# Last stage with seven block products, a sine of the shifted remainder, and low parts on GpSimd

**Profiler page.** How to read it: one execution, slowest core, us unless ns; L and a number is a source line. 1 busy time by engine, 2 the same in 40 slices (tenths; PEclk the granted TensorE clock), 3 DMA queues, 4 the chain that set the end, 5 groups by cost and what they waited for, 6 DMA issues and landing times.

```text
span 1008.4 us, 14994 instructions
## 1 busy us (share of the span) xinstructions
PE 986.4 (98%) x4348; PEld 810.2 (80%) x4348; DVE 852.4 (85%) x1199; ACT 569.5 (56%) x1002; POOL 514.4 (51%) x426
## 2 busy tenths in 40 slices
PE   7799999999999999999999999999999999999998
PEld 6677888888888888777788888888888888888886
DVE  4779988787887878998888888888888888888886
ACT  5455544444444444545766666666666666566664
POOL 3006877777777777778343333333333333333333
PEclk9899999999999999999999999999999999999999
DMA  9731000000000000011100000000000000000000
GB/s 362 291 78 49 15 22 1 1 0 0 0 0 0 0 0 0 21 42 42 43 1 21 1 22 21 0 20 0 20 0 20 20 0 20 0 20 10 10 20 21
DMA packets 17905, 30.66 MB, mean 30 GB/s; under 512 B 6986, under 2 KB 13778, under 8 KB 17106
## 3 DMA queue, kind: packets, MB, share of 16 engines
q1 hardware_dynamic: 16436, 23.29, 6.7%
q0 software_dynamic: 1440, 7.02, 1.8%
HBM read 24.10 MB, written 6.21 MB: 30 GB/s over the span
## 4 chain that ended last, share of the span: by engine, by line
PE 52%; DVE 1%; ACT 0%; issue 0%; DVEq 0%; ACTq 0%
PE bank L832 26%; PE bank L917 9%; PE bank L918 8%; PE bank L919 8%; PE bank L864 0%; PE bank L866 0%; PE bank L865 0%; ACT gh L467 0%; DVE gl L669 0%; DVE gv L665 0%; DVE val L624 0%; ACT wo2h L496 0%; DVE yo L704 0%; ACT rnd L490 0%; DVE wo2l L685 0%
## 5 line engine op out<-in xcount | busy, mean ns | idle before, releaser
L287 POOL TENSOR_TENSOR sq<-sn 128x502 f32<-128x502 f32 x192 | 197.3, 1028 | 324.4 <-ACT sn L480 324.4
L669 DVE TENSOR_TENSOR gl<-gv,gh 128x502 fp32r<-128x502 f32 x192 | 201.5, 1049 | 58.3 <-ACT gh L467 55.3
L490 ACT ACTIVATE rnd<-bank 128x502 f32<-128x502 f32 x192 | 113.5, 591 | 173.5 <-PE bank L832 173.4
L273 POOL TENSOR_TENSOR al<-act_,ah 128x502 fp32r<-128x502 f32 x144 | 190.8, 1346 | 6.8 <-ACT ah L413 6.5
L268 POOL TENSOR_TENSOR act_<-gate,val 128x502 f32<-128x502 f32 x72 | 116.4, 1616 | 124.1 <-DVE val L624 123.9
L917 PE MATMUL bank<-gh,wo2h 128*128 128x502 f32 x384 | 149.9, 390 | 1.6 <-DVE gl L669 1.5
L832 PE MATMUL bank<-x1h,w2h 128*128 128x502 f32 x384 | 149.9, 390 | 0.0
L918 PE MATMUL bank<-gl,wo2h 128*128 128x502 f32 x384 | 149.7, 390 | 0.0
L413 ACT ACTIVATE ah<-act_ 128x502 fp32r<-128x502 f32 x144 | 89.5, 625 | 106.8 <-PE bank L866 68.1
L832 PE MATMUL bank<-x1l,w2h 128*128 128x502 f32 x384 | 149.6, 390 | 0.0
L919 PE MATMUL bank<-gh,wo2l 128*128 128x502 f32 x384 | 149.5, 389 | 0.0
(11 more groups left out here) (119 smaller groups left out, 1596.5 us busy)
## 6 DMA issues: line engine op xcount, KB each, us to landing
xin<-xq SPq DMA_DIRECT2D x6, 1032.0 KB, 8.0
out<-yo SPq DMA_DIRECT2D x11, 502.0 KB, 2.8
tev<-tev_d POOLq DMA_DIRECT2D x6, 756.0 KB, 9.7
wraw<-w SPq DMA_DIRECT2D x6, 512.0 KB, 6.9
todd<-todd_d POOLq DMA_DIRECT2D x3, 752.0 KB, 8.6
stage<-w SPq DMA_DIRECT2D x4, 512.0 KB, 3.6
stage<-wo SPq DMA_DIRECT2D x4, 512.0 KB, 3.9
stage<-wo SPq DMA_DIRECT2D x4, 384.0 KB, 3.8
```

Source lines behind the costliest of these rows:

```text
L273: nc.gpsimd.tensor_tensor(al[:, f % 2, s, :], act_[:, s, :], ah[:, f % 2, s, :].bitcast(F32), ALU.subtract).then_inc(a_lo, 1)
L287: nc.gpsimd.tensor_tensor(sq[:, f % 2, :], sn[:, f % 2, :], sn[:, f % 2, :], ALU.mult).then_inc(sqs, 1)
L669: nc.vector.tensor_tensor(gl[:, f % 4, :], gv[:, f % 2, :], gh[:, f % 4, :].bitcast(F32), ALU.subtract).then_inc(g_lo, 1)
```

**Starting point.**

- time, median of 3 runs: 1009.09 us (1008.86 to 1009.41)
- profiled execution, its own time: 1010.22 us
- its span in the trace: 1008.4 us
- TensorE (PE) busy: 986.4 us, 98%
- VectorE (DVE) busy: 852.4 us, 85%
- ScalarE (ACT) busy: 569.5 us, 56%
- GpSimd (POOL) busy: 514.4 us, 51%
- mean granted TensorE clock: 0.997

**Reference program.**

```python
def _attn_ref(x):                      # x: (2, 3008, 256)
    X = np.fft.fft(x, axis=1)
    X = np.fft.fft(X, axis=2)
    return X.real.astype(np.float32)

def _moe_ref(x, w_gate, w_val, w_out): # 6016 tokens, 256 wide, 1536 hidden
    gate = 1.0 / (1.0 + np.exp(-(x @ w_gate)))
    val = x @ w_val
    return (gate * val @ w_out).astype(np.float32)

def _moe2_ref(x, w_in, w_out):         # 256 wide, 2048 hidden
    h = x @ w_in
    g = h * np.cos(h)
    return (g @ w_out).astype(np.float32)
```

**Patch.** The tokens of a pair of chunks and the two 128-row halves of the input, with two hidden tiles, are treated as a 2 x 2 by 2 x 2 block product. It is computed by seven block products instead of eight, with sums of the blocks of the weights and of the tokens made beforehand. One group of work (`quad`) now is two hidden tiles by two chunks, four tiles of before; there are 48 of them (6 pairs of chunks x 8). The partial sums stay in one PSUM bank (`CHAIN`) that goes on being added to, and are copied or added into the three other banks by ScalarE and VectorE. The cosine is taken as the sine of the remainder shifted by a quarter turn, which removes the square; the rounding is done by converting to int32. The low parts of `gv` and of the token blocks are made by GpSimd. The second stage's results go to DRAM and are read back one pair of chunks at a time, and the weight sums are prepared in chunks 1 to 4 of the second stage and in the first eight quads.

The core of the diff (TensorE, then ScalarE, VectorE and GpSimd):

```diff
+        def product(bank, fp, w, x, s, start):
+            passes = ((w2_op(fp, 0, w), x2_op(s, 0, x)), (w2_op(fp, 0, w), x2_op(s, 1, x)), (w2_op(fp, 1, w), x2_op(s, 0, x)))
+            for m, (w_, x_) in enumerate(passes):
+                done = nc.tensor.matmul(bank, w_, x_, start=start and m == 0, stop=m == 2, skip_group_check=not start)
+            return done
+
+        def back(p, q, e, first):
+            g = p * QN + q
+            f, s = 2 * q + (e >= 2), e in (1, 2)
+            pe.wait_ge(g_lo, 4 * g + e + 1)
...
+            if q == 0 and e < 2:
+                if first:
+                    pe.wait_ge(y1_ev, 4 * PCH)
+                else:
+                    for done in (y2_a, y2_d):
+                        pe.wait_ge(done, 2 * p - 1 + e)
             for h in range(HALVES):
                 w = slice(h * P, h * P + P)
...
+                hi, lo = wo2[q][:, 0, f % 2, w], wo2[q][:, 1, f % 2, w]
+                nc.tensor.matmul(YC[s][h][:, 0:NC], hi, gh[:, e, :], start=q == 0 and e < 2, stop=False)
+                nc.tensor.matmul(YC[s][h][:, 0:NC], hi, gl[:, e, :], start=False, stop=False)
+                done = nc.tensor.matmul(YC[s][h][:, 0:NC], lo, gh[:, e, :], start=False, stop=q == QN - 1 and e >= 2)
+            done.then_inc(outs2, 1)
+
+        def quad(p, q, s, first, after_first=False):
...
+                pe.wait_ge(gvs, 4 * g - 3)
+            product(bank_of(q, CHAIN), q, A11, B11, s, True).then_inc(m_p1, 1)
+            old(0)
...
+                pe.wait_ge(gvs, 4 * g - 1)
+            product(bank_of(q, C12), q, S1, T1_, s, True).then_inc(m_p5, 1)
+            pe.wait_ge(p1_cp, g + 1)
+            product(bank_of(q, C11), q, A12, B21, s, False).then_inc(m_11, 1)
+            product(bank_of(q, CHAIN), q, S2, T2_, s, False).then_inc(m_v, 1)
+            old(1)
...
+            pe.wait_ge(v_p5, g + 1)
+            product(bank_of(q, CHAIN), q, S3, T3_, s, False).then_inc(m_u3, 1)
+            product(bank_of(q, C12), q, S4, B22, s, False).then_inc(m_12, 1)
+            old(3)
+            pe.wait_ge(u3_p5, g + 1)
+            product(bank_of(q, CHAIN), q, A22, T4_, s, False).then_inc(m_21, 1)
+            old(2)
```

```diff
+        def quad(p, q, s, first, last):
...
+            nc.scalar.activation(bank_of(q, C11), bank_of(q, CHAIN), ACT.Copy).then_inc(p1_cp, 1)
+            if not new:
+                back_hi(g - 1, 2)
+                sine(g - 1, 3)
+            if not first and q == 1:
+                evac_c(p - 1, 1)
+            if not last:
+                for j in HIS.get(q, ()):
+                    split_hi(p + 1, j, 1 - s)
+            if not new:
+                back_hi(g - 1, 3)
+            round_of(g, q, 0)
+            sine(g, 0)
...
+            back_hi(g, 0)
+            round_of(g, q, 1)
+            round_of(g, q, 2)
+            sine(g, 1)
+            round_of(g, q, 3)
+            sine(g, 2)
+            if not first and q == 0:
+                evac_c(p - 1, 0)
+            back_hi(g, 1)
```

```diff
+        def quad(p, q, first):
...
+                remainder(g - 1, q - 1, 3)
+                value(g - 1, q - 1, 3)
...
+            if not first and q == 1:
+                evac_c(p - 1, 1)
+            dve.wait_ge(m_p5, g + 1)
...
+            nc.vector.tensor_copy(p5[:, :], bank_of(q, C12)).then_inc(p5_cp, 1)
+            dve.wait_ge(m_v, g + 1)
+            dve.wait_ge(p5_cp, g + 1)
+            nc.vector.tensor_tensor(bank_of(q, C12), p5[:, :], bank_of(q, CHAIN), ALU.add).then_inc(v_p5, 1)
+            remainder(g, q, 0)
...
+            dve.wait_ge(m_u3, g + 1)
...
+            value(g, q, 0)
...
+            remainder(g, q, 1)
...
+            remainder(g, q, 2)
+            value(g, q, 1)
+            if not first and q == 0:
+                evac_c(p - 1, 0)
+            value(g, q, 2)
```

```diff
+        def back_lo(g, e):
+            pool.wait_ge(g_hi, 4 * g + e + 1)
+            nc.gpsimd.tensor_tensor(gl[:, e, :], gv[:, e, :], gh[:, e, :].bitcast(F32), ALU.subtract).then_inc(g_lo, 1)
...
-            nc.gpsimd.tensor_tensor(sq[:, f % 2, :], sn[:, f % 2, :], sn[:, f % 2, :], ALU.mult).then_inc(sqs, 1)
```

More of the change, by code:

```diff
@@ L37 @@
 CW = 2 * P
-NO, NH = 4, 4
-LAG1, LAG2 = 2, 4
-PART_AT = (2, 5, 8, 12)
-WARM = 20
[L42 to L45, removed]
+NO = 4
+LAG1 = 2
+QN = T2 // 2
+BLK, OPS = P, 7
+WOP = OPS * BLK
+EARLY = 4
+WARM = 20
+A11, A12, A22, S1, S2, S3, S4 = range(OPS)
+B11, B21, B22, T1_, T2_, T3_, T4_ = range(OPS)
+SUMS = {2: (0, 2), 3: (1,), 4: (3,)}
+HIS = {2: (0,), 3: (1, 2), 4: (3, 4), 5: (5,), 6: (6,)}
+LOS = {3: (0,), 4: (1,), 5: (2, 3), 6: (4, 5), 7: (6,)}
+TURN = float(np.nextafter(np.float32(2 * np.pi), np.float32(0)))
+TWO_PI = float(np.float32(2 * np.pi))
+SCALE1, SCALE2 = min(((float(a), float(np.float32(1 / (2 * np.pi * float(a))))) for a in np.float32(1) + np.arange(4096) * np.float32(2.0 ** -23)),
+                     key=lambda v: abs(v[0] * v[1] * 2 * np.pi - 1))
 def place(nc, name, at, shape, dt):
@@ L53, in place, with build @@
         return ctx.enter_context(nc.sbuf_tensor(name, shape, dt))
-def build(nc, xq, todd_in, tev_in, ident_in, dtab, w1, wo1, w2, wo2, out):
+def build(nc, xq, todd_in, tev_in, ident_in, dtab, w1, wo1, w2, wo2_in, out):
     top = ExitStack()
@@ L222, in _, with load_w2 @@
-        outs = out.rearrange("(h p) n -> p h n", p=P)
[L224 to L233, removed]
+        def load_w2(i):
+            if i > EARLY:
+                sp.wait_ge(w2_lo, i - 1)
+            elif i:
+                sp.wait_ge(w2_lo, min(i, EARLY - 1))
+            else:
+                sp.wait_ge(o1_lo, NO)
+            sp.dma_start(pre[:, slot_of(i), 0:4, :].rearrange("p a n -> p (a n)"), w2[i]).then_inc(w2_in[slot_of(i)], 16)
@@ new lines, in spill @@
+        def spill(c):
+            sp.wait_ge(y1_ev, 4 * c + 4)
+            sp.dma_start(x1_d[:, c * 4 * NC:(c + 1) * 4 * NC], xr[:, :, :].rearrange("p a n -> p (a n)")).then_inc(x_out, 16)
+        for c in range(EARLY):
+            load_w2(c)
+            spill(c)
+        load_w2(EARLY)
+        load_w2(EARLY + 1)
+        sp.wait_ge(bv, (PCH - 1) * T1)
+        sp.wait_ge(x_out, 16)
+        sp.dma_start(xr0[:, :, :].rearrange("p a n -> p (a n)"), x1_d[:, 0:4 * NC]).then_inc(x_back, 16)
+        spill(PCH - 2)
@@ new lines, in _, with store @@
+        for i in range(3):
+            load_wo2(i)
+        spill(PCH - 1)
+        sp.wait_ge(x_out, 16 * PCH)
+        reload(1)
+        for i in range(3, QN):
+            load_wo2(i)
+            if i + 3 < QN:
+                load_w2(i + 3)
+        outs = out.rearrange("(h p) n -> p h n", p=P)
+        def store(p, s):
+            for done in (y2_a, y2_d):
+                sp.wait_ge(done, 2 * p + s + 1)
+            sp.dma_start(outs[:, :, bass.ds((2 * p + s) * NC, NC)], yo[:, s, :, :]).then_inc(y_out[s], 16)
@@ L234, in _ @@
+        with sp.Fori(1, PCH - 1) as p:
+            reload(p + 1)
+            store(p - 1, 0)
+            store(p - 1, 1)
+        store(PCH - 2, 0)
+        store(PCH - 2, 1)
+        store(PCH - 1, 0)
+        for h, done in enumerate((y2_a, y2_d)):
+            sp.wait_ge(done, 2 * PCH)
             sp.dma_start(outs[:, h, (TCH - 1) * NC:TCH * NC], yo[:, 1, h, :]).then_inc(y_out[1], 16)
-        sp.wait_ge(y_out[0], 16 * (TCH // 2))
-        sp.wait_ge(y_out[1], 16 * (TCH // 2 + 1))
+        sp.wait_ge(y_out[0], 16 * PCH)
@@ L276, in _ @@
             low(0, f, f < 2)
-        with pool.Fori(1, PCH) as c:
+        with pool.Fori(1, PCH - 1) as c:
             for f in range(T1):
                 low(c, f, False)
[L282 to L286, removed]
-            nc.gpsimd.tensor_tensor(sq[:, f % 2, :], sn[:, f % 2, :], sn[:, f % 2, :], ALU.mult).then_inc(sqs, 1)
-        for f in range(T2):
-            square(0, f, f < 2)
@@ L291, in _ @@
-        with pool.Fori(1, TCH) as c:
-            for f in range(T2):
-                square(c, f, False)
+        for f in range(T1):
+            low(PCH - 1, f, False)
+            if 4 <= f < 9:
+                split_lo(0, f - 4, 0)
+        def back_lo(g, e):
[3 more added lines that the diff above has]
+            g = p * QN + q
+            if not (first and q == 0):
+                for e in range(1, 4):
+                    back_lo(g - 1, e)
+            if not last:
+                for j in SUMS.get(q, ()):
+                    if j == 0:
+                        pool.wait_ge(x_back, 16 * p + 32)
+                        pool.wait_ge(t_hi, OPS * p + OPS)
+                        pool.wait_ge(t_lo, OPS * p + OPS)
+                    elif j == 1:
+                        pool.wait_ge(t_sum, 4 * p + 5)
+                    elif j == 3:
+                        pool.wait_ge(t_sum, 4 * p + 7)
+                    combine_x(j)
+            back_lo(g, 0)
+            if first:
+                pool.wait_ge(o2_hi, q + 1)
+                nc.gpsimd.tensor_tensor(wo2[q][:, 1, :, :], stage_o[:, q % 3, :].rearrange("p (t n) -> p t n", n=D),
```

(243 more changed lines are left out.)

183 lines of the change are left out of this document (90 added, 93 removed).

**Outcome.** Faster: a run takes 0.67% less time than it did.

| | before | changed |
|---|---|---|
| time, median of 5 runs | 1009.41 us (1008.86 to 1011.58) | 1002.92 us (1001.93 to 1004.62) |
| ratio | | 0.9933 (95% interval 0.9915 to 0.995) |
| profiled execution: time, span | 1010.22, 1008.4 us | 1001.93, 1000.1 us |

The account below looks back on a forecast made before the run. The prediction took TensorE to bound the last stage: 1009 - 32 (144 matmuls fewer) + 7 (emptying output banks) + 4 (weight preparation) + 2 (small waits) = 990 us, range 979 to 1005 us.

Parts of the forecast that it names:

- TensorE bounds the last stage, and 144 matmuls fewer save 32 us.: Last stage: TensorE busy 519.07 of 520 us; a quad needs 45 matmuls instead of 48, 144 x 0.225 = 32 us less.
- Each engine's work fits under 10.1 us a quad.: Per quad: ScalarE at most 8 us, VectorE 7.4 us, GpSimd 8.2 us, each under TensorE's 10.1 us.
- The chain (sum, value, high part, rounding, sine, value, remainder, sine, value, copy, next sum) has about 0.5 us of slack in a quad.: Links through the other engines, from a quad's third product on the chain bank to the next sum: only about 0.5 us slack.
- Emptying the output banks costs 1.5 us at each of five new pairs of chunks, 7 us.: At each new pair of chunks output banks are emptied behind sine 2 while TensorE wants them: about 1.5 us, five times, 7 us.
- In the first eight quads the preparation of weights stretches the chain by some 4 us together.: First eight quads of the last stage: weight preparation lengthens the chain, adding some 4 us in total.
- Small waits of 2 us elsewhere, and a tail as long as before.: Outside the other terms: small waits add 2 us, and the tail stays about as long.
- The way to a slower kernel: the chain sets the pace at 11.2 us a quad.: Last stage: chain, not TensorE, sets 11.2 us a quad instead of 10.8, 19 us longer, 1028 us; chance of slower 0.07.

**Why the prediction was right in its direction and its gain too large.**

The forecast was 990 us (979 to 1005) and a gain of 19 us; the changed kernel took 1002.92 us and gained 6.5. The range held the time, the size did not hold.

The main cause of the outcome: seven products instead of eight do take some 32 us off TensorE, and most of that is spent again in the last stage, above all in its first pass (the first pair of chunks, 8 quads of 48), where the chain through VectorE and ScalarE, not TensorE, sets the pace. There the distance of two quads was 13.2 us, and 10.25 us in the later passes. What makes the chain long there is the preparation of the second half of the weight blocks, which stands between its links. With that preparation left out, the same quads took 10.45 us and the kernel 0.9826 of the time of before instead of 0.9933, 10.8 us less.

- *TensorE bounds the last stage, and 144 matmuls fewer save 32 us.* Right. The distance of two tiles was 2.73 us before and that of two quads is 10.25 us in the later passes, against 10.92 for four tiles; over 48 quads 144 matmuls are 32.8 us.
- *Each engine's work fits under 10.1 us a quad.* Right for the later passes. The price of a low part on GpSimd was taken from the square, 1.03 us; it measures 1.29 us. The forecast allowed eight GpSimd operations, which would then be 10.3 us; but a quad of the later passes has at most six, 7.7 us, and TensorE does not wait there outside the turns of the passes.
- *The chain (sum, value, high part, rounding, sine, value, remainder, sine, value, copy, next sum) has about 0.5 us of slack in a quad.* The mechanism was right, the size a little off. One more VectorE operation of 1.33 us in each later quad made it 1.01 us longer, one of 0.80 us made it 0.48 us longer: 0.3 us of slack.
- *Emptying the output banks costs 1.5 us at each of five new pairs of chunks, 7 us.* The later passes do lose 7.7 us, in the last quad and the first two of each (10.5, 11.1 and 10.6 us instead of 10.25), but not all of it by that mechanism. TensorE's waits for ScalarE's emptying add to 2.9 us in five turns. At the start of each pass it also waits 0.40 us or more for a low part of the token blocks from GpSimd, which the forecast does not have. No run took the two apart, so that the sum came out is in part luck.
- *In the first eight quads the preparation of weights stretches the chain by some 4 us together.* This is the step that failed. That term was put in without being summed. The preparation alone cost 10.8 us, and the first pass with the start of the stage lost 18.6 us. A quad of the first pass carries 2.3 us of sums (0.28, 0.28, 0.42 and 1.27 us) and 1.17 us of low parts on VectorE, and 0.94 us of high parts on ScalarE, 4.4 us in all. The quad took 2.93 us longer than a later one; leaving out the split into high and low parts saved 1.94 of that, and the sums and their loads with it another 0.79. Over the first pass that is the 11 us. Leaving out the output weights of quads 1 to 7 on GpSimd and ScalarE, which the forecast does not have at all, saved 3 to 4 us, more than half of it at the turn to the second pass. Some 4 us are left for the start of the stage, where TensorE stood for 2.2 us at the first output product and ran the following matmuls at the lower clock. With quad 0's output weights made first, one quad was 1.75 us shorter in the trace, but the kernel's time did not move clear of the noise. The remainder was taken apart by no run.
- *Small waits of 2 us elsewhere, and a tail as long as before.* The end takes 1.2 us more: TensorE waits 1.22 and 1.16 us there for the last low parts from GpSimd, where before it waited twice 0.34 us for low parts from VectorE. Not forecast at all: the last stage begins 3.0 us earlier in the one pair of traces. The cause is open. The weight splitting of before (2.3 and 2.2 us on VectorE, four times from 408 to 465 us) is no longer there, but six more kernels without it reached the same point only 0.5 to 2.6 us ahead of the kernel before, so a good part of the 3.0 us is how executions differ.
- *The way to a slower kernel: the chain sets the pace at 11.2 us a quad.* It did so, at 13.2 to 13.9 us, but in four quads of 48. Put into the later passes too, one more VectorE operation brought their quads to 11.26 us, and the kernel to 1044.3 us.

**What to carry to other kernels.**

Where a change takes work from the bounding engine and hands the other engines a chain with dependences, busy shares say nothing about the pace: lay out the chain of one period, find its slack, and then add whatever else shares those engines in each stretch, startup work above all. Between the links of a chain with 0.3 us of slack, one added operation came back with all but those 0.3 us, and 4.4 us of preparation on two engines came back with 2.7 us. Sum such work from the rows, operation by operation, as the main term was.

**What the runs showed of the hardware.**

A VectorE operation with all operands in SBUF that starts while a GpSimd operation is under way ends only behind that one; those with an operand in PSUM run on. In the changed kernel a subtraction of 128 columns took 0.28 us where GpSimd was idle (492.15 us) and 1.27 us at 494.45 us. It ended at 495.72, 0.14 us behind the first of these GpSimd operations, which ended at 495.58. The second is from the run with an added VectorE operation of 384 columns, which ended at 707.15, 0.42 us behind it:

```profile
494.23 1.35 POOL L376 TENSOR_TENSOR wo<-stage_o,wo 128x512 fp32r<-128x512 f32 x1
```

```profile
704.20 2.53 POOL L355 TENSOR_TENSOR gl<-gv,gh 128x502 fp32r<-128x502 f32 x2 [0.82 <-ACT gh L595]
```

So the lag grows with the columns, as if the work on them began only there. The remainders and values, with one operand in PSUM, keep their 0.67 us beside GpSimd. The Trainium skill, page "SBUF — State Buffer", section "SBUF: two separate sides", says that the two engines share a port pair which one of them holds for a whole instruction, the other standing still, and names a VectorE operation with two SBUF inputs against a GpSimd operation that reads SBUF as such a case; the trace agrees.

The granted TensorE clock fell to its lower level, 1.2 GHz, after an idle time of 2.22 us that had 1.6 us of matmuls and an idle time of 0.58 us ahead of it (windows of the changed kernel: stretch; busy us and instructions of PE, PEld, DVE, ACT, POOL; granted clock; DMA):

```profile
482.00:484.00 2.00, 0.12 (x1) 0.15 (x1) 1.65 (x3) 1.73 (x5) 1.78 (x2) 0.84 0.31 129
484.00:486.00 2.00, 2.00 (x5) 1.65 (x6) 1.26 (x2) 2.00 (x5) 1.39 (x2) 0.50 0.94 261
486.00:488.00 2.00, 2.00 (x8) 1.62 (x8) 1.14 (x2) 0.68 (x2) 1.62 (x2) 0.80 0.93 369
488.00:490.00 2.00, 2.00 (x10) 1.64 (x9) 1.31 (x3) 0.59 (x1) 0.80 (x1) 1.00 0.08 24
```

The matmuls there started 0.42 us apart instead of 0.2275. All six kernels with this wait (2.19 to 2.25 us) show a granted clock of 0.50 to 0.55 in a stretch of 2 us behind it; in the run without the output weights of quads 1 to 7 it was 0.50 from 484 to 490 us. With the idle time cut to 0.95 us, the clock stayed at 1.00 throughout.

A subtraction of two SBUF tensors of 502 columns, the low part of a value, takes GpSimd 1.29 us; the square of one tensor took 1.03 us.
